# Attention with two layers of experts: the first W2 split in heads 3 to 6, and new places for pads, register loads, gates and the clearing of Q

## The chip, the cores and the metric

The kernel runs on one core of one Trainium2 chip. The metric is the device time of one execution in microseconds (us). Lower is better.

## The reference

```
x = attention(q, k, v)        # 4 x 8 heads, 1152 keys, head size 64; q is averaged in pairs: 576 queries
x = x as [2304 tokens, 512]
# first experts: a token is computed only if x @ w_skip > 0, otherwise it passes unchanged
e = argmax(x @ w_gate);  g = softmax(x @ w_gate)[e]
y = x + g * (relu(x @ w1[e]) @ w2[e])              # 8 experts, 512 -> 1024 -> 512
# second experts, on all 2304 tokens, with weights of their own
e = argmax(y @ w_gate2); g = softmax(y @ w_gate2)[e] * sigmoid(y @ w_ogate)[e]
out = g * (relu(y @ w1b[e]) @ w2b[e])
```

## The kernel before

Five engines run programs of their own that meet at semaphores: TensorE (PE) multiplies and transposes, VectorE (DVE), ScalarE (ACT) and GpSimd (POOL) do the rest, SyncE (SP) issues loads. Each engine takes its instructions in order. All orders are written out by hand.

**Attention** goes over 32 heads, `body(h)` for h = -2 to 32, on every engine. In body(h) TensorE makes the scores of head h (L553, L554), 15 blocks of a first product for head h + 1 of which VectorE takes the maxima (L540; `block_max`, L997), the weighted sums of head h - 1 (`weighted`, L570), and transposes K and Q of head h + 2 (L491). Nine times a head ScalarE makes exponentials (`exps`, L816), and GpSimd adds them up (L439, L442). At the end of body(h) VectorE runs `negate_max(h + 1)` and `divide(h - 1)`: den, rden, tmpL (L1016), the rows of x (L1021) and the logits (L1025). `weighted(h, 0)`, near the head of TensorE's body(h + 1), waits for the tmpL of divide(h - 1), because it writes to the bank of PSUM that tmpL is read from.

**Routing.** After each batch of 8 heads VectorE picks an expert for each token in 18 route steps (`route_step`): steps 0 to 7 choose the experts, 8 to 10 turn ranks from TensorE (`ranks_of_batch`) into positions, 11 to 16 make the gates, 17 writes `posu`. For the first three batches the steps are strewn over body(9) and body(10), body(17) and body(18), body(25) and body(26). For the last one they run in a row after the last head. GpSimd then scatters the rows into the buffer `xs` in DRAM (L448), sorted by expert.

**Experts.** Tokens are read back in tiles of 128 rows (L395, a ring of four). Each expert's last tile may be short, so behind every expert's rows a pad of 128 rows is written first (`pad_regions`, L321, eight per layer, each after a register load of the expert's count). Products are made in two parts for accuracy: W2 is split into a high part W2H (`w2_high` on ScalarE, L788, four chunks) and a low part W2L = W2R - W2H (`w2_low` on VectorE, L1173, four chunks), and the hidden activations into hTh and hTl (L1180). Per tile TensorE runs `up` (L706, 64 products), transposes the next tile (L491), then `down`: hTh with W2H and W2L (L719, L720), hTl with W2H (L723), in two parts. In every tile VectorE copies the next tile first, then makes the low parts of the next expert's W2, then hTl. ScalarE issues the loads of W1 and W2 (2 MB each); the ones of expert 2 are issued once tile 0 is transposed. The first layer's tiles are routed on the way out for the second layer (`tile_route`), and at its end the tables are made anew (`make_tables`). m is 0 for the first layer and 1 for the second.

Of the kernel before, what the change touches and what calls it, by code (L numbers as in the profile page):

```python
# [5 lines left out]
def attention_moe_moe(nc, q, k, v, w_skip, w_gate1, w1a, w2a, w_gate2, w_ogate, w1b, w2b, out):  # L6
# [13 lines left out]
    PN = 128  # L20
# [44 lines left out]
    with ctx:  # L65
# [21 lines left out]
        M_O = -(-(M_X + 4 * XRW) // 64) * 64  # L87
        M_L0 = M_O
# [24 lines left out]
        OT = at("OT", M_O, [PN, HQ])  # L113
        SR = D + 1
        ST = at("ST", M_O + 4 * HQ, [SR, HQ])
# [11 lines left out]
        trif = sb("trif", [PN, PN])  # L127
# [9 lines left out]
        assert M_P + 8 * FC * DM + 8 * F <= M_K and M_K + 4 * (DC * F + FC * DM) <= M_A and M_X + 4 * DC * F <= M_O  # L137
        assert 2 * HQ <= FC * DM
# [34 lines left out]
        gsel = sb("gsel", [OP, NT])  # L173
# [7 lines left out]
        idx_i = sb("idx_i", [OP, NT], i32)  # L181
        idx_f = sb("idx_f", [OP, NT])
        rev_i = sb("rev_i", [PN, E], i32)
        base_i = sb("base_i", [PN, NR], i32)
        tileno_i = sb("tileno_i", [1, TAB], i32)
# [9 lines left out]
        basef = sb("basef", [1, NR + 1])  # L195
# [15 lines left out]
        tpos = sb("tpos", [PN, 1])  # L211
# [70 lines left out]
        rt_R, rt_rank = sem("rt_R"), sem("rt_rank")  # L282
# [40 lines left out]
        WCH = 4  # L323
        WF = FC // WCH
# [5 lines left out]
        def _(sp):  # L330
# [158 lines left out]
        def _(pe):  # L489
# [121 lines left out]
            def ranks_of_batch(b):  # L611


                pe.wait_ge(rt_R, b + 1)
# [162 lines left out]
        def _(act):  # L777
# [6 lines left out]
            def w2_high(m, w):  # L784

                for c in range(WCH):
# [59 lines left out]
            def body(h):  # L846
# [46 lines left out]
            for m in range(2):  # L893
                pad_regions(act, m, range(E // 2, E))
# [3 lines left out]
                if m == 0:  # L898
                    act.wait_ge(out_done, NH)
                    act.wait_ge(w_lo[0], 1)  # L900
                    load_w2(2)
                    for u in range(2):
                        act.wait_ge(rt_scat[u], 16 * TB * (B // 2))
# [392 lines left out]
```

## Time and profile before

| | |
|---|---|
| three timed runs | 1258.02, 1255.83, 1257.56 us; median 1257.56 |
| profiled execution | 1266.61 us; span of the instructions 1264.8 us |
| mean granted TensorE clock | 0.952 of full speed (2.4 GHz) |
| busy: TensorE, VectorE, ScalarE, GpSimd | 1128.5, 762.5, 545.0, 435.6 us |
| share of TensorE, VectorE, ScalarE, GpSimd in the span | 89, 60, 43, 34% |
| DMA | 132.57 MB, 105 GB/s on average |

Busy shares are averages over stages that differ: attention runs up to 684.4 us, the first experts from 705.9 to 938 us, the second ones from 949.6 us to the end. How long an instruction waits, and for whom, stands in the rows of the section after the next.

### The profile page before, as it was taken

The numbers are of one execution on the slowest core, as the hardware profiler recorded it, in microseconds if no ns is written. First come the engines' busy times: TensorE is split into PE (matmuls) and PEld (weight loads), VectorE is DVE, ScalarE is ACT, GpSimd is POOL, SyncE is SP. The second block draws the span as 40 slices with busy tenths as digits, with TensorE's granted clock in tenths as the row PEclk, the third lists the DMA queues.
The fourth block names the chain that finished last, engine by engine and source line by source line (L and its number), as shares of the span: only waits on it lengthen the run. The fifth ranks groups of instructions, "written<-read, shape, count | busy, mean of one in ns | idle before, by whom it ended". The sixth has DMA issues, their size and how long they took to land.

```text
span 1264.8 us, 21764 instructions
## 1 busy us (share of the span) xinstructions
PE 1128.5 (89%) x7630; PEld 923.3 (73%) x7630; DVE 762.5 (60%) x1710; ACT 545.0 (43%) x945; POOL 435.6 (34%) x335
## 2 busy tenths in 40 slices
PE   6899998889898889988994699999949999999996
PEld 4666676666665666756673699999938999999996
DVE  6565666566667566675655377667654555656551
ACT  2455554445554455443543344444414334443420
POOL 0566555476565666546665100000000000000000
PEclk9799998899999999998998799999978999999998
DMA  4162222132222322223115671318485427141100
GB/s 117 47 190 66 66 58 66 38 97 65 66 50 64 86 66 65 58 57 85 29 30 200 231 276 41 134 59 291 169 319 185 139 85 277 50 159 50 33 17 13
DMA packets 74396, 132.57 MB, mean 105 GB/s; under 512 B 11040, under 2 KB 29472, under 8 KB 74320
## 3 DMA queue, kind: packets, MB, share of 16 engines
q10 hardware_dynamic: 26240, 69.22, 15.2%
q1 hardware_dynamic: 43424, 50.58, 14.8%
q0 software_dynamic: 4656, 11.79, 2.7%
q8 instruction: 44, 0.72, 0.2%
q14 instruction: 32, 0.26, 0.1%
HBM read 106.12 MB, written 19.24 MB: 99 GB/s over the span
## 4 chain that ended last, share of the span: by engine, by line
PE 79%; DVE 13%; ACT 3%; issue 3%; DMA 1%; SPq 1%; POOL 0%; POOLq 0%; another core or an unknown queue 0%; DVEq 0%; ACTq 0%
PE PS L706 22%; PE PS L570 9%; PE PS L491 9%; DVE mx L997 6%; PE PS L553 6%; PE PS L540 6%; PE PS L719 6%; PE PS L720 6%; PE PS L723 6%; PE PS L554 5%; DVE KA L980 2%; DVE KA L977 2%; ACT arena_p L816 1%; PE PS L583 1%; PE PS L607 1%
## 5 line engine op out<-in xcount | busy, mean ns | idle before, releaser
L442 POOL TENSOR_TENSOR arena_a<-arena_a,arena_p 128x576 f32<-128x576 f32 x224 | 323.3, 1443 | 163.6 <-ACT arena_p L816 149.7
L997 DVE TENSOR_REDUCE mx<-PS 128x1 f32<-128x384 f32 (+1 forms) x480 | 250.8, 550 | 146.6 <-PE PS L540 142.4
L706 PE MATMUL PS<-moe,W 128*128 128x128 f32 x2432 | 282.9, 278 | 1.5 <-ACT moe L897 1.5
L706 PEld LDWEIGHTS PS<-moe,W 128*128 128x128 f32 x2432 | 280.0, 194 | 4.0 <-ACT moe L897 2.3
L816 ACT ACTIVATE arena_p<-PS 128x576 f32<-128x576 f32 x288 | 187.3, 651 | 220.1 <-PE PS L554 211.3
L553 PE MATMUL PS<-QHT,KA 128*128 128x288 f32 x576 | 194.2, 340 | 0.4 <-ACT QLT L827 0.4
L540 PE MATMUL PS<-KA,QHT 128*128 128x384 f32 (+1 forms) x480 | 179.0, 376 | 11.2 <-DVE mx L997 10.6
L570 PE MATMUL PS<-arena_p,arena_a 128*64 128x288 f32 x1152 | 170.8, 435 | 7.2 <-DVE R L1065 6.1
L554 PE MATMUL PS<-QLT,KB 65*128 65x288 f32 x576 | 174.3, 306 | 0.0
L1173 DVE TENSOR_TENSOR W2L<-W2R,W2H 128x1024 fp32r<-128x1024 f32 x148 | 171.0, 1217 | 0.7 <-ACT W2H L788 0.7
L788 ACT CAST W2H<-W2R 128x1024 fp32r<-128x1024 f32 x148 | 144.0, 1047 | 46.0 <-PE PS L723 41.3
L491 PE MATMUL PS<-ident,arena_a 128*128 128x128 f32 (+4 forms) x480 | 97.0, 302 | 60.9 <-DVE KA L983 38.2
L491 PEld LDWEIGHTS PS<-ident,arena_a 128*128 128x128 f32 (+4 forms) x480 | 57.7, 146 | 114.8 <-issue 78.4
L919 ACT ACTIVATE hTh<-PS 128x512 fp32r<-128x512 f32 x76 | 45.3, 597 | 195.2 <-PE PS L706 195.2
L553 PEld LDWEIGHTS PS<-QHT,KA 128*128 128x128 f32 x576 | 114.7, 199 | 19.1 <-issue 16.0
L570 PEld LDWEIGHTS PS<-arena_p,arena_a 128*64 128x64 f32 x1152 | 79.2, 143 | 64.0 <-issue 27.3
L481 POOL DMA_INDIRECT out<-moe,oidx x23 | 22.8, 991 | 294.9 <-DVE moe L1262 294.9
L719 PE MATMUL PS<-W2H,hTh 128*128 128x512 f32 x304 | 123.5, 406 | 0.0
L720 PE MATMUL PS<-W2L,hTh 128*128 128x512 f32 x304 | 119.1, 392 | 0.0
L540 PEld LDWEIGHTS PS<-KA,QHT 128*128 128x128 f32 (+1 forms) x480 | 90.7, 190 | 35.6 <-DVE mx L997 31.0
L554 PEld LDWEIGHTS PS<-QLT,KB 65*128 65x128 f32 x576 | 114.0, 198 | 0.0
L464 POOL DMA_INDIRECT xs<-moe,tpu x16 | 15.7, 981 | 225.5 <-DVE tpu L1219 225.5
(171 smaller groups left out, 1145.7 us busy)
## 6 DMA issues: line engine op xcount, KB each, us to landing
W<-in_moe_w ACTq DMA_DIRECT2D x16, 2048.0 KB, 14.3
W2R<-in_moe_w ACTq DMA_DIRECT2D x16, 2048.0 KB
moe<-xs SPq DMA_DIRECT2D x40, 258.0 KB, 4.3
arena_a<-in_k SPq DMA_DIRECT2D x32, 288.0 KB, 2.9
arena_a<-in_v SPq DMA_DIRECT2D x32, 288.0 KB, 2.8
KB<-KA SPq DMA_DIRECT2D x32, 288.0 KB, 3.1
arena_a<-in_q SPq DMA_DIRECT2D x32, 256.0 KB, 3.1
xs<-padrow ACTq DMA_DIRECT2D x8, 258.0 KB, 3.7
```

The costliest lines, as they stand in the source:

```text
L442: nc.gpsimd.tensor_tensor(Acc[u], Acc[u], P[u][:, t, :], ALU.add).then_inc(acc_step, 1)
L491: return nc.tensor.transpose(o, i, ident[0:n, 0:n])
L540: nc.tensor.matmul(PS[0:n, MXB + b % 2, 0:KB_], QHT[g % 3][:, t * PN:t * PN + n], KA[g % 3][:, c * KB_:(c + 1) * KB_], start=True, stop=Tr ...
L553: nc.tensor.matmul(o, KA[g % 3][:, t * PN:(t + 1) * PN], QHT[g % 3][:, cols], start=True, stop=False)
L554: last = nc.tensor.matmul(o, KB[u][:, t * PN:(t + 1) * PN], QLT[u][:, cols], start=False, stop=True)
L570: last = nc.tensor.matmul(PS[64 * half:64 * half + D, OB, 0:HQ], Vt[u][:, t, :], P[u][:, t, half * HQ:(half + 1) * HQ], start=(t == 0), st ...
L706: last = nc.tensor.matmul(PS[:, HB + f // 4, (f % 4) * PN:(f % 4 + 1) * PN], W1[s][:, d, f * PN:(f + 1) * PN], xT[:, d, :], start=(d == 0) ...
L719: nc.tensor.matmul(PS[:, YB, 0:DM], hTh[:, f, :], W2H[s][:, f, :], start=(f == 0), stop=False)
L720: nc.tensor.matmul(PS[:, YB, 0:DM], hTh[:, f, :], W2L[s][:, f, :], start=False, stop=False)
L816: nc.scalar.activation(P[u][:, t, :].rearrange("p (a c) -> p a c", a=2), PS[:, b:b + 2, 0:HQ], ACT.Exp, scale=SCALE).then_inc(exp_done, 1)
L997: vec.reduce_max(mx3[0:n, t, c:c + 1], PS[0:n, MXB + b % 2, 0:KB_], AX.X).then_inc(pr_max, 1)
L1173: ins = vec.tensor_tensor(W2L[s][:, f, :], W2R[s][:, f, :], W2H[s][:, f, :].bitcast(f32), ALU.subtract)
```

## The change

Six edits go together.

1. **The first W2.** ScalarE's four high parts of the first expert's W2, made after the last head's exponentials, and VectorE's four low parts, made behind the tables of the first layer, are now made one at a time in heads 3, 4, 5 and 6 (`SPLIT_IN`). To make room, the tiles OT and ST get memory of their own (they lay where W2L is), and some constants move to where W2H will be.
2. **Pads.** SP issued the pads of experts 0 to 3 and ScalarE those of 4 to 7. Now SP issues pad 0, then the first tile, then pads 5 to 7, and ScalarE 1 to 4. All pads are still waited for ahead of the second tile.
3. **Register loads.** SP loads the number of tiles and the first tile's row ahead of the waits for the scatters, no longer behind them.
4. **Gates.** In the last batch's route the gates (steps 11 to 16) come ahead of the ranks (8 to 10), and TensorE's ranks wait for step 5 instead of the first operation of step 6.
5. **Clearing of Q.** VectorE clears only the part of the two Q buffers that no load fills (64 x 128 instead of 128 x 640 elements each).
6. ScalarE waits for the scatters ahead of the load of W2 and not between it and that of W1.

```diff
@@ after the layout
-        OT = at("OT", M_O, [PN, HQ])
+        OT = sb("OT", [PN, HQ])
-        ST = at("ST", M_O + 4 * HQ, [SR, HQ])
+        ST = sb("ST", [SR, HQ])
-        trif = sb("trif", [PN, PN])
+        trif = at("trif", M_H0, [PN, PN])
+        SPLIT_IN = [3, 4, 5, 6]
@@ SP
             for m in range(2):
-                pad_regions(sp, m, range(E // 2))
+                pad_regions(sp, m, range(1))
                 sp.wait_ge(tables[m], 1)
+                tiles = sp.value_load(tend_i[m][0:1, E - 1:E], min_val=E, max_val=MAXT)
+                first = sp.value_load(row_i[m][0:1, 0:1], min_val=0, max_val=NR * RS - PN)
                 if m == 0:
                     for u in range(2):
                         sp.wait_ge(rt_scat[u], 16 * TB * (B // 2))
                 else:
                     sp.wait_ge(ob_free, 1)
                 sp.wait_ge(pad_first[m], 16)
-                tiles = sp.value_load(tend_i[m][0:1, E - 1:E], min_val=E, max_val=MAXT)
+                sp.dma_start(xring[:, 0:ROW], xs[ds(first, PN), :]).then_inc(x_in[m], 16)
+                pad_regions(sp, m, range(E // 2 + 1, E))
...
-                for n in range(XR):
-                    if n == 1:
-                        sp.wait_ge(pads[m], 16 * (E - 1))
-                    wait(sp, x_in[m], 16 * n)
+                sp.wait_ge(pads[m], 16 * (E - 1))
+                for n in range(1, XR):
+                    sp.wait_ge(x_in[m], 16 * n)
                     load_x(n, n)
@@ PE
-                pe.wait_ge(rt_R, b + 1)
+                pe.wait_ge(rt_chain, b * RT_CHAIN + 6)
@@ ACT, end of body(h)
                 if h == NH - 1:
                     load_w2(1)
                     load_w1(1)
+                if h in SPLIT_IN:
                     act.wait_ge(w2_in[0], 16)
-                    w2_high(0, 0)
+                    w2_high(0, 0, [SPLIT_IN.index(h)])
...
-                pad_regions(act, m, range(E // 2, E))
+                pad_regions(act, m, range(1, E // 2 + 1))
@@ DVE
-                ins = vec.memset(view["qraw"][u], 0.0)
+                ins = vec.memset(view["qraw"][u][Q_LAST:, (QT - 1) * 2 * D:], 0.0)
...
                 if has(h + 1):
                     negate_max(h + 1)
+                if h in SPLIT_IN:
+                    w2_low(0, 0, 0, [SPLIT_IN.index(h)])
                 if has(h - 1):
                     divide(h - 1)
...
-            for n in range(sum(RT_STEPS)):
-                route_step(B - 1, n)
+            for done, n in enumerate([*range(8), *range(11, 17), 8, 9, 10, 17]):
+                route_step(B - 1, n, done)
...
-            w2_low(0, 0, 0)
```

On VectorE, at the end of body(3), the rows before are these (names are tiles, `mx` the maxima, `arena_x` the rows of x; what is waited for stands in brackets):

```order
L997 TENSOR_REDUCE mx<-PS 64x1 [waits pr_done] x3
L1002 TENSOR_REDUCE arena_a<-mx 128x5 [waits q_lo,pr_max]
L1010 TENSOR_SCALAR den<-PS 96x6 [waits out_done]
L1012 RECIPROCAL rden<-den 96x6 [waits norm]
L1016 TENSOR_TENSOR tmpL<-PS,rden 96x150 [waits norm]
```

and now these, where line numbers are those of the changed kernel:

```order
L996 TENSOR_REDUCE mx<-PS 64x1 [waits pr_done] x3
L1001 TENSOR_REDUCE arena_a<-mx 128x5 [waits q_lo,pr_max]
L1100 TENSOR_TENSOR W2L_70<-W2R_66,W2H_68 128x1024 [waits w_hi0]
L1009 TENSOR_SCALAR den<-PS 96x6 [waits out_done]
L1011 RECIPROCAL rden<-den 96x6 [waits norm]
L1015 TENSOR_TENSOR tmpL<-PS,rden 96x150 [waits norm]
```

A low part, with a wait for ScalarE, has come in between negate_max and divide; the same holds in body(4), body(5) and body(6).

On ScalarE, at the same place, the rows now are these (before, they were the same without the CAST; the ACTIVATE ahead of it is the ninth exponential of head 3, the ones behind it belong to head 4):

```order
L825 CAST QLT_59<-PS 65x384 [waits qlt_done]
L825 CAST QLT_59<-PS 65x192 [waits qlt_done]
L814 ACTIVATE arena_p<-PS 128x576 [waits qk_done]
L786 CAST W2H_68<-W2R_66 128x1024 [waits w2_in0]
L814 ACTIVATE arena_p<-PS 128x576 [waits qk_done,acc_step,pv_done]
```

The high part has come in behind the head's last exponential.

On SP, at the way into the first experts, these rows stood from the last pad to the second tile:

```order
L321 DMA xs<-padrow 128x516
L391 TENSOR_LOAD tend_i [waits rt_scat1,pad_first0,rt_scat0,tables0]
L391 ISA x2
L394 TENSOR_LOAD row_i
L394 ISA x2
L395 ISA
L395 DMA moe<-xs 128x516
L394 TENSOR_LOAD row_i [waits x_in0,pads0]
```

and now, from the one pad on:

```order
L316 DMA xs<-padrow 128x516
L381 TENSOR_LOAD tend_i [waits tables0]
L381 ISA x2
L382 TENSOR_LOAD row_i
L382 ISA x2
L389 ISA [waits pad_first0,rt_scat1,rt_scat0]
L389 DMA moe<-xs 128x516
L315 TENSOR_LOAD cnt_i [waits counts0]
L315 ISA x2
L316 ISA
L316 DMA xs<-padrow 128x516
```

The two loads have gone ahead of the wait for the scatters, and three pads, each with a register load, have come in between the first and the second tile.

## Rows read from the trace of the kernel before

**Rows 1.** The page's chain that ended last, shares of the span by engine.

```profile
PE 79%; DVE 13%; ACT 3%; issue 3%; DMA 1%; SPq 1%; POOL 0%; POOLq 0%; another core or an unknown queue 0%; DVEq 0%; ACTq 0%
```

**Rows 2.** Stretches: length, busy time of each engine, granted clock, DMA share, GB/s.

```profile
core 0: us, PE busy (x) PEld busy (x) DVE busy (x) ACT busy (x) POOL busy (x), PEclk, DMA share, GB/s
106.71:125.82 19.11, 17.47 (x124) 12.87 (x123) 12.24 (x26) 9.96 (x20) 11.60 (x9) 1.00 0.24 63
225.20:253.02 27.82, 22.66 (x130) 16.54 (x130) 16.86 (x38) 10.72 (x22) 11.79 (x9) 0.82 0.17 43
229.60:232.90 3.30, 3.30 (x15) 2.26 (x12) 0.00 (x0) 0.00 (x0) 0.00 (x0) 0.50 0.02 5
558.20:561.60 3.40, 3.40 (x25) 2.51 (x25) 0.80 (x3) 0.44 (x1) 0.00 (x0) 1.00 0.00 0
```

**Rows 3.** The page's groups: low and high parts; busy us, mean ns.

```profile
L1173 DVE TENSOR_TENSOR W2L<-W2R,W2H 128x1024 fp32r<-128x1024 f32 x148 | 171.0, 1217 | 0.7 <-ACT W2H L788 0.7
L788 ACT CAST W2H<-W2R 128x1024 fp32r<-128x1024 f32 x148 | 144.0, 1047 | 46.0 <-PE PS L723 41.3
```

**Rows 4.** Timeline of ScalarE, end of body(4): start us, us.

```profile
125.64 0.65 ACT L816 ACTIVATE arena_p<-PS 128x576 f32<-128x576 f32 x1 [0.35 <-PE PS L554]
```

**Rows 5.** Timeline of VectorE, divide(3) at the end of body(4).

```profile
126.11 0.16 DVE L1010 TENSOR_SCALAR den<-PS 96x6 f32<-96x6 f32 x1 [2.46 <-PE PS L607]
...
126.52 0.31 DVE L1016 TENSOR_TENSOR tmpL<-PS,rden 96x150 f32<-96x150 f32 x1
...
127.22 0.85 DVE L1025 TENSOR_TENSOR L<-L,tmpL 96x150 f32<-96x150 f32 x1
```

**Rows 6.** Timeline of GpSimd there.

```profile
121.81 6.08 POOL L442 TENSOR_TENSOR arena_a<-arena_a,arena_p 128x576 f32<-128x576 f32 x4 [1.80 <-ACT arena_p L816]
```

**Rows 7.** Timeline of TensorE there, weighted(4, 0).

```profile
126.95 1.68 PE L570 MATMUL PS<-arena_p,arena_a 128*64 128x288 f32 x12
```

**Rows 8.** Timeline of TensorE, body(10), weighted(9, 0).

```profile
228.82 2.49 PE L570 MATMUL PS<-arena_p,arena_a 128*64 128x288 f32 x12 [2.04 <-DVE R L1065]
```

**Rows 9.** Timeline of VectorE, last route and low parts of the first W2.

```profile
684.49 0.25 DVE L1065 TENSOR_TENSOR R<-PS,regbase 96x96 f32<-96x96 f32 x1 [0.55 <-PE PS L626]
...
690.75 4.61 DVE L1173 TENSOR_TENSOR W2L<-W2R,W2H 128x1024 fp32r<-128x1024 f32 x4
```

**Rows 10.** Timeline of GpSimd, third and fourth of the last six scatters.

```profile
690.41 0.92 POOL L448 DMA_INDIRECT xs<-arena_x,posu  x1 [0.30 <-issue]
691.63 4.54 POOL L448 DMA_INDIRECT xs<-arena_x,posu  x1 [0.31 <-issue]
```

**Rows 11.** The chain that ended last, 697.3 to 705.9 us: start us, us.

```profile
697.70 3.63 DMA xs<-arena_x,posu
...
702.75 2.57 DMA moe<-xs
```

**Rows 12.** Timelines, way into the second experts: SP's pads, its tiles, VectorE's last table.

```profile
939.62 4.26 SPq L321 DMA_DIRECT2D xs<-padrow  x4
946.25 17.78 SPq L395 DMA_DIRECT2D moe<-xs  x6
...
942.23 0.17 DVE L1163 CAST row_i<-row_f 1x32 int32<-1x32 f32 x1
```

**Rows 13.** Pads' landing; tiles' landing 660 to 740 us; SP's waits 700 to 725 us.

```profile
DMA to landing us min/median/max: 3.6/4.1/4.8
...
moe<-xs SPq DMA_DIRECT2D x7, 258.0 KB, 6.1
...
SPq L394 <- DMA moe<-xs: 14.8, 3, 7.9
```

**Rows 14.** Timeline of TensorE, first L723 of the first and of the second experts.

```profile
719.16 1.08 PE L723 MATMUL PS<-W2H,hTl 128*128 128x512 f32 x4
...
963.41 1.08 PE L723 MATMUL PS<-W2H,hTl 128*128 128x512 f32 x4
```

**Rows 15.** Timeline of VectorE, first microseconds.

```profile
1.01 1.27 DVE L941 MEMSET arena_a<- 128x640 f32 x2 [0.88 <-PEq L1285]
...
5.99 0.69 DVE L977 TENSOR_TENSOR KA<-PS,KA 64x512 fp32r<-64x512 f32 x1
```

More of the change, by code:

```diff
@@ L136, in attention_moe_moe @@
         hTl = at("hTl", M_P + 8 * FC * DM + 4 * F, [PN, FC, PN], f32r)
-        assert M_P + 8 * FC * DM + 8 * F <= M_K and M_K + 4 * (DC * F + FC * DM) <= M_A and M_X + 4 * DC * F <= M_O
-        assert 2 * HQ <= FC * DM
+        assert M_P + 8 * FC * DM + 8 * F <= M_K and M_K + 4 * (DC * F + FC * DM) <= M_A and M_X + 4 * DC * F <= M_L0
         moe = at("moe", M_A, [PN, (XR + 4) * ROW + 2 * DM])
@@ L180, in attention_moe_moe @@
         ring_i = sb("ring_i", [1, TAB], i32)
-        idx_i = sb("idx_i", [OP, NT], i32)
+        idx_i = at("idx_i", M_H0 + 4 * PN, [OP, NT], i32)
         idx_f = sb("idx_f", [OP, NT])
-        rev_i = sb("rev_i", [PN, E], i32)
-        base_i = sb("base_i", [PN, NR], i32)
-        tileno_i = sb("tileno_i", [1, TAB], i32)
+        rev_i = at("rev_i", M_H0 + 8 * PN, [PN, E], i32)
+        base_i = at("base_i", M_H0 + 8 * PN + 64, [PN, NR], i32)
+        tileno_i = at("tileno_i", M_H0 + 8 * PN + 128, [1, TAB], i32)
         cnt = sb("cnt", [1, E])
@@ L782, in load_w2, with w2_high @@
                 act.dma_start(W2R[w % W2S][:, :, :], w2_v[w // E][w % E]).then_inc(w2_in[w % W2S], 16)
-            def w2_high(m, w):
-                for c in range(WCH):
+            def w2_high(m, w, chunks=range(WCH)):
+                for c in chunks:
                     f = slice(c * WF, (c + 1) * WF)
@@ L899, in _ @@
                     act.wait_ge(out_done, NH)
+                    for u in range(2):
+                        act.wait_ge(rt_scat[u], 16 * TB * (B // 2))
                     act.wait_ge(w_lo[0], 1)
                     load_w2(2)
-                    for u in range(2):
-                        act.wait_ge(rt_scat[u], 16 * TB * (B // 2))
                     load_w1(2)
@@ L1055, in route_step @@
                 elif n == 6:
-                    vec.tensor_reduce(Rsum[:, :], R_b.rearrange("p t a e -> p (a e) t"), AX.X,
-                                      ALU.add).then_inc(rt_R, 1)
+                    vec.tensor_reduce(Rsum[:, :], R_b.rearrange("p t a e -> p (a e) t"), AX.X, ALU.add)
                     ins = vec.tensor_tensor(R[:, T, 0, :], gc_b[:, :, 1, :], L[:, T, 1 + 2 * E:NL], ALU.mult)
@@ L1093, in route_step, with w2_low @@
                     ins.then_inc(rt_chain, 1)
+            def w2_low(m, w, before, chunks=range(WCH)):
+                s = w % W2S
+                for c in chunks:
+                    f = slice(c * WF, (c + 1) * WF)
+                    dve.wait_ge(w_hi[m], before + (c + 1))
+                    ins = vec.tensor_tensor(W2L[s][:, f, :], W2R[s][:, f, :], W2H[s][:, f, :].bitcast(f32),
+                                            ALU.subtract)
+                    if c == WCH - 1:
+                        ins.then_inc(w_lo[m], 1)
             def body(h):
@@ L1165, in _ @@
             make_tables(0, PS[0:1, 5, 0:E])
-            def w2_low(m, w, before):
-                s = w % W2S
-                for c in range(WCH):
-                    f = slice(c * WF, (c + 1) * WF)
-                    dve.wait_ge(w_hi[m], before + (c + 1))
-                    ins = vec.tensor_tensor(W2L[s][:, f, :], W2R[s][:, f, :], W2H[s][:, f, :].bitcast(f32),
-                                            ALU.subtract)
-                ins.then_inc(w_lo[m], 1)
             def h_low(m, i, part):
```

15 lines of the change are left out of this document (6 added, 9 removed).

## Prediction

> **What bounds the kernel now.** The page's chain by engine comes first [rows 1]: TensorE makes 79% of it, VectorE 13%. So work hidden behind TensorE costs nothing, and everything that TensorE waits for costs its full length. The stretches say where that is so [rows 2]. A head of attention takes 19.11 us, TensorE busy for 17.47 of them at full clock, with VectorE, ScalarE and GpSimd well under it. A head in which VectorE also routes took 27.82 us. The stretches without TensorE are the three ways in: the first microseconds, 684.4 to 705.9 us (attention to the first experts), and some 934 to 949.6 us (first to second experts). The sum below is made against the profiled execution (span 1264.8 us, its own time 1266.6 us), and the difference is added to the median of the three timed runs, 1257.56 us, which is 0.7% less; 0.7% of the difference is a tenth of a microsecond. A measurement here tells 0.2%, 2.5 us, from no change.
>
> **The first W2 in heads 3 to 6.** Before, ScalarE made the four high parts at the end of attention while TensorE ran the last weighted sums, and VectorE the four low parts at 690.75 us. Now body(h) has one of each for h = 3, 4, 5, 6. The low part (L1173, 1.22 us, [rows 3]) stands on VectorE between negate_max(h+1) and divide(h-1), and waits for its high part (L788, 1.05 us), which stands on ScalarE behind exps(h, 8). I place it in body(4), all heads being alike. ScalarE begins the ninth exponential at 125.64 and ends it at 126.29 [rows 4]; the high part then ends at about 127.3. VectorE could have begun divide(3) at 126.11 [rows 5], but now stands at the low part. At 127.3 GpSimd is in the fourth of four sums that run from 121.81 to 127.89 [rows 6]. L1025, whose two inputs lie in SBUF as the low part's do, began at 127.22 and took 0.85 us [rows 5], so it ended just behind that GpSimd sum. I let the low part wait for it too: it runs from 127.9 and lets divide begin at about 129.05. From the start of divide to the end of tmpL (L1016) is 0.72 us [rows 5], so tmpL ends at 129.8. For that tmpL waits weighted(4, 0), the next thing in TensorE's queue. It began at 126.95 before [rows 7]. TensorE stands for 129.8 - 126.95 = 2.85 us, and nothing in its queue may pass. Without the wait for GpSimd it would be 127.3 + 1.14 + 0.72 - 126.95 = 2.2 us. What follows hangs on TensorE (K's transposes, the copies, the maxima) and slides with it, so I see nothing that gives the time back: four times 2.85 is **11.4 us**, bounds 9 and 11.4.
>
> The trace has this kind of stall. In the head behind a routing head the same L570 stood 2.04 us for VectorE's L1065 [rows 8], and that head is the one of 27.82 us [rows 2]. Its clock tells the rest: the stretch after the stall has a granted clock of 0.50, where TensorE was busy without a gap, so at 1.2 GHz half of 3.4 us is lost, 1.7 us. The same stall in the third batch ends at 558.1, and the stretch behind it stayed at 1.00 [rows 2]. A stall of 2.85 us should lower the clock more readily than one of 2.04: I take three of four, 3 x 1.7 = **5.1 us**. Bounds: none, and two such drops for each stall, 13.6 us.
>
> **Way into the first experts.** (a) In the last route the gates go ahead of the ranks, and TensorE starts ranks two operations earlier. VectorE stood 0.55 us for the rank sums [rows 9]; now gates fill it. The other operations are the same: -0.5 us until posu. (b) The fourth of six row scatters took 4.54 us on GpSimd where the one ahead of it took 0.92 [rows 10]. It began at 691.63 and ended at 696.17, and VectorE's four low parts ran from 690.75 to 695.36 [rows 9]. With the low parts gone I expect 0.92: -3.6 us. (c) The last scatter, issued at 697.70, landed 3.63 us later, and SP issued the first tile at 702.75 [rows 11], 1.42 us after the landing, because two values were loaded from memory in between. Those loads now stand ahead of the wait. Some 0.2 us remain: -1.2 us. The first tile so leaves at 702.75 - 5.3 = 697.45.
>
> (d) What is late next is the second tile. Pads 5, 6 and 7 now stand behind the first tile in SP's queue, and tile 1 waits for all pads. Four pad issues took 4.26 us at the second entry [rows 12], 1.3 us each, so the last leaves at 701.35. A pad lands in 4.1 us (3.6 to 4.8, [rows 13]): 705.45. The register load and issue of tile 1 bring 706.2. By then ScalarE has sent both weight loads (4 MB), as it does once the first tile is transposed. Before, tile 1 went ahead of them. The seven tile loads around there took 6.1 us in the middle, two of them free of the weights, and SP waited 7.9 us for the tile sent with the weights moving [rows 13]. I take 7: tile 1 is there at 713.2. Behind it VectorE copies it (0.43), makes the low part of W2 of expert 1 (4.55 to the next start) and hTl (0.69), 5.8 us with gaps. TensorE needs hTl for L723, at 719.16 before [rows 14], so 713.9 when all is 5.3 earlier. It gets it at 719.0: **+5.1 us**. Bounds: tile 1 in 2.6 us, like one without weights, 708.8 and so +0.7 (0 if the pads are quick too); in 8.2, +6.3. TensorE again stands after a short run, so I add one more drop of the clock, +1.7 us (0 to 3.4). This entry sums to -5.3 + 5.1 + 1.7 = **+1.5 us**, between -5.3 and +4.4.
>
> If the tile and the weights share the engines evenly, (d) is smaller: the tile takes at most twice its free 2.6 us [rows 11], so it is there at 711.4, the stall is 3.3 us and the entry -0.3. The wait of 7.9 us speaks against it, so I keep 7. The Trainium skill, "DMA: Bandwidth & Descriptors", section on queues, rings and completion order, says that it is so: each DMA engine takes turns between the queues that have work for it, a packet at a time.
>
> **Way into the second experts.** Here SP issued four pads in a row from 939.62, then loaded its two values, and the first tile left at 946.25 [rows 12]. Now one pad, and then the wait for the tables, whose last row was written at 942.23 + 0.17 [rows 12]. The two loads take 1.0 to 1.9 us with the pads moving: 943.4 to 944.3. Pad 0 left at 939.62 and lands 3.6 to 4.8 us later, 943.2 to 944.4. I take 944.1: **-2.1 us** (-1.5 to -2.7). The second tile is late here too, but no weights move: pads sent by 948.0, landed 952.1, tile 1 there at 955.6, hTl at 961.4, and L723 needs it at 963.41 - 2.1 = 961.3 [rows 14]. Nothing to pay, and nothing to spare.
>
> **Way into attention.** Clearing Q takes 1.27 us for two [rows 15] and now a tenth of the elements: some 0.3 to 0.4. Q's loads leave 0.9 us earlier, and so does all that follows on VectorE. But L977, at 5.99 [rows 15], also needs K's first copy, which comes no earlier, so I count about half: **-0.5 us** (0 to -0.9). The new places in memory and the constants under W2H cost nothing: same instructions, and nobody waits.
>
> **The sum:** 11.4 + 5.1 + 1.5 - 2.1 - 0.5 = +15.4; 1257.6 + 15.4 = **1273.0 us**.
>
> **The rivals.** *Half of it:* the low part doesn't wait for GpSimd (9.0), the clock never falls, tile 1 is in time (-5.3), -2.1, -0.5: +1.1, 1258.7 us; the mixtures lie between this and 1273. For it speaks that a 2.04 us stall left the clock alone once in three; against it, the 0.85 us of L1025 [rows 5]. 0.16 for cases below 1265. *Faster:* the split costs TensorE nothing. It needs tmpL at 126.95, so a low part that ends before 126.2; that would be so if weighted(h, 0) had other work ahead of it, or the high part ran before exps(h, 8). Then the stalls and all drops of the clock fall away, and with tile 1 half in time (2.5): 1257.6 - 5.3 + 2.5 - 2.1 - 0.5 = 1252.2 us. The order of both queues speaks against it: 0.09. It decides when a head loses under 0.7 us: the entries then give 5.4 us, and 4 x 0.7 leaves the 2.5 us that can be told. *The scatter stays slow:* the 4.54 us came from the pads' traffic and not from the low parts. Then 3.6 us stay in the entry, tile 1 leaves later with no less to pay, and the sum is 1273.0 + 3.6 = 1276.6 us. For it speaks that the scatter begun at 690.41 shared 0.57 us with the first low part and still took 0.92 [rows 10]; against it, that the slow one ended 0.8 us behind the last low part. The Trainium skill, "SBUF — State Buffer", section on who interferes with whom, takes this rival's side: a VectorE operation on two tensors takes only the read side of the port pair it shares with GpSimd, while descriptors need the write side (it marks this as inferred). 0.12.
>
> **How the numbers follow.** The forecast, stalls with some drops of the clock, 1265 to 1281: 0.63 (0.15 of it with tile and weights sharing evenly, 1273.0 - 1.8 = 1271.2 us). Half of it 0.16, scatter 0.12, faster 0.09. The range of 1260 to 1280 leaves out the faster case, the lowest of "half of it", and the highest with double drops. Slower by over 0.2% (above 1260.1) 0.86, within 0.2% 0.05 (from "half of it"), faster 0.09.
>
> **What would show it.** Heads with L570 preceded by an idle of 2 to 3 us at the four ends of body(3) to body(6), and a granted clock of 0.50 behind most of them; a period of 21.5 to 24 us there, 19.1 elsewhere. Six scatters of 0.92 us; first tile sent 16 us or less after the ranks' start, no register load between landing and issue; L1246 waiting for tile 1, and L723 for hTl in the first tile; first tile of the second experts 5.2 us after the last count. I am wrong in the main thing if the four heads keep 19.1 us.

## The result and the profile after

The changed kernel takes **1279.39 us** (median of four runs, 1273.2 to 1283.82) against 1257.79 us of the kernel before, run beside it (1255.83 to 1262.3). The ratio is 1.0163, 95% interval 1.0112 to 1.0214: slower, and the interval leaves open whether by more than 2%. The forecast was 1273.0 us in a range of 1260 to 1280.

The profiled execution of the changed kernel took 1273.2 us, the shortest of its four; that of the kernel before took 1266.61 us, more than any of its timed ones. Executions of one kernel differ here mostly with TensorE's granted clock (the kernel before: mean 0.963 to 0.946, as a rule the lower the longer), which in the profiles falls at other places of attention each time. So two profiles can't simply be subtracted: stretch by stretch they can.

The page after, its chain by engine and the group of the low parts (busy us, mean ns, idle before and its releaser):

```profile
PE 78%; DVE 13%; issue 3%; ACT 3%; DMA 2%; SPq 0%; another core or an unknown queue 0%; POOL 0%; POOLq 0%; DVEq 0%; ACTq 0%
...
L1100 DVE TENSOR_TENSOR W2L<-W2R,W2H 128x1024 fp32r<-128x1024 f32 x148 | 173.4, 1232 | 14.3 <-ACT W2H L786 14.3
```

The shares by engine hardly move [rows 1], but the low parts now find VectorE idle for 14.3 us in all, where it was 0.7 [rows 3]: these are the four waits for a late high part, 3.6 us each. Stretches of the changed kernel, each from the last back_logits of one head to that of the next: the one with the stall at the end of body(3), the one with that at the end of body(4), and, inside it, the time behind the stall (length, busy time by engine, granted clock, DMA share, GB/s):

```profile
106.36:128.22 21.86, 17.50 (x123) 13.00 (x123) 13.35 (x27) 10.79 (x21) 11.56 (x9) 1.00 0.21 54
128.22:151.70 23.48, 19.13 (x124) 13.96 (x123) 13.34 (x27) 10.81 (x21) 11.57 (x9) 0.93 0.20 51
132.75:136.16 3.41, 3.41 (x17) 2.19 (x14) 1.31 (x3) 0.00 (x0) 0.00 (x0) 0.50 0.02 5
```

A head of 19.11 us [rows 2] became one of 21.86 with TensorE's work unchanged at 17.50, or one of 23.48 where the clock was granted at 0.50, 1.2 GHz, for 3.41 us in which TensorE was never idle. The end of body(5) in the timelines of ScalarE, GpSimd, VectorE and TensorE (start us, us):

```profile
151.51 0.65 ACT L814 ACTIVATE arena_p<-PS 128x576 f32<-128x576 f32 x1 [0.35 <-PE PS L552]
152.06 1.04 ACT L786 CAST W2H<-W2R 128x1024 fp32r<-128x1024 f32 x1
...
147.72 6.06 POOL L440 TENSOR_TENSOR arena_a<-arena_a,arena_p 128x576 f32<-128x576 f32 x4 [1.80 <-ACT arena_p L814]
...
153.13 1.73 DVE L1100 TENSOR_TENSOR W2L<-W2R,W2H 128x1024 fp32r<-128x1024 f32 x1 [3.58 <-ACT W2H L786]
...
155.19 0.31 DVE L1015 TENSOR_TENSOR tmpL<-PS,rden 96x150 f32<-96x150 f32 x1
...
155.60 1.21 PE L568 MATMUL PS<-arena_p,arena_a 128*64 128x288 f32 x8 [2.70 <-issue]
```

This is the forecast's first step row for row. The high part starts behind the ninth exponential and ends at 153.10. The low part starts at 153.13, takes 1.73 us where one alone takes 1.22, and ends 1.08 us behind GpSimd's fourth sum (147.72 + 6.06 = 153.78). tmpL ends at 155.50, TensorE goes on at 155.60. Its idle time is put down to "issue", but the row of tmpL, 0.1 us earlier, shows what it waited for. The four stalls are 2.70 to 2.73 us.

The way into the first experts: GpSimd's third to fifth scatter, the chain from the last scatter to hTl, and TensorE's first L721.

```profile
701.20 0.92 POOL L446 DMA_INDIRECT xs<-arena_x,posu  x1 [0.30 <-issue]
702.43 0.92 POOL L446 DMA_INDIRECT xs<-arena_x,posu  x1 [0.30 <-issue]
703.65 0.92 POOL L446 DMA_INDIRECT xs<-arena_x,posu  x1 [0.30 <-issue]
```

```profile
704.88 5.13 DMA xs<-arena_x,posu
710.20 0.39 SPq L389
...
713.61 2.29 DMA xs<-padrow
715.92 0.27 SPq L393
716.63 6.39 DMA moe<-xs
...
728.14 0.61 DVE hTl L1182
```

```profile
728.79 0.51 PE L721 MATMUL PS<-W2H,hTl 128*128 128x512 f32 x1 [1.14 <-DVE hTl L1182]
```

The fourth scatter is issued in 0.92 us and no longer in 4.54 [rows 10]. But the last one, issued at 704.88, lands after 5.13 us and no longer 3.63 [rows 11]. The first tile leaves 0.19 us behind that landing. The second tile leaves behind pads 5 to 7, takes 6.39 us to land, and TensorE stands 1.14 us for what is made from it.

### The profile page after: what moved, and what is told of

It reads as the page before. It is cut to its first block, busy times and chain, and to the rows that moved or that the text cites. A ratio compares the mean times of both kernels' runs of the same rounds, so it can differ in the third digit from the quotient of the medians.

```text
span 1271.4 us, 21763 instructions
## 1 busy us (share of the span) xinstructions
PE 1127.5 (89%) x7630; PEld 923.1 (73%) x7630; DVE 763.7 (60%) x1710; ACT 544.5 (43%) x945; POOL 432.5 (34%) x335
## 4 chain that ended last, share of the span: by engine, by line
PE 78%; DVE 13%; issue 3%; ACT 3%; DMA 2%; SPq 0%; another core or an unknown queue 0%; POOL 0%; POOLq 0%; DVEq 0%; ACTq 0%
PE PS L704 21%; PE PS L568 10%; PE PS L489 9%; PE PS L551 6%; PE PS L538 6%; DVE mx L996 6%; PE PS L717 6%; PE PS L721 6%; PE PS L718 5%; PE PS L552 5%; DVE KA L979 2%; DVE KA L976 2%; ACT arena_p L814 1%; PE PS L581 1%; PE PS L605 1%
## 5 line engine op out<-in xcount | busy, mean ns | idle before, releaser
L1100 DVE TENSOR_TENSOR W2L<-W2R,W2H 128x1024 fp32r<-128x1024 f32 x148 | 173.4, 1232 | 14.3 <-ACT W2H L786 14.3
```

What stands on the lines that cost most here:

```text
L1100: ins = vec.tensor_tensor(W2L[s][:, f, :], W2R[s][:, f, :], W2H[s][:, f, :].bitcast(f32), ALU.subtract)
```

## The experiments

In the table every time comes from the profiled execution of the kernel named. "Behind" means from the last back_logits of attention (679.43 us before, 690.74 after), the point at which the ways in begin. "First L721" is the first product with hTl, whatever its line number in the kernel named. The ratios below come with 95% intervals and can differ by up to 0.2% from the quotient of the two medians beside them.

| kernel | heads 3 to 6, us | fourth scatter | first tile sent, behind | tile 1: sent to copied | first L721 behind (idle ahead) | first tile of the second experts, behind |
|---|---|---|---|---|---|---|
| before | 76.39 | 4.54 | 23.32 | 2.76 | 39.73 | 266.8 |
| after | 90.58 | 0.92 | 19.47 | 6.54 | 38.06 (1.1) | 263.0 |
| e1 no split in heads | 76.34 | 4.53 | 20.71 | 8.61 | 41.43 (2.2) | 267.8 |
| e2 split alone | 93.63 | 0.92 | 23.39 | 2.80 | 40.33 | 267.2 |
| e3 low part a head later | 76.36 | 0.92 | 18.67 | 8.45 | 39.48 (2.2) | 267.8 |
| e3b low part behind divide | 78.47 | 0.92 | 19.06 | 9.00 | 39.91 (2.2) | 268.3 |
| e4 low parts twice | 93.21 | 4.53 | 20.70 | 8.17 | 41.96 (2.2) | 268.9 |
| e5 one-input work instead | 93.69 | 0.92 | 18.86 | 8.53 | 39.37 (2.2) | 267.2 |
| e6 e3, pads as before | 76.37 | 0.92 | 21.55 | 2.71 | 39.51 | 266.6 |
| e9 e3, weights behind tile 1 | 76.38 | 0.92 | 19.10 | 2.84 | 36.89 | 261.8 |
| e10 e9, old clearing of Q | 76.38 | 0.92 | 19.05 | 2.85 | 36.62 | 261.6 |
| e11 e1, weights behind tile 1 | 76.37 | 4.53 | 21.05 | 2.86 | 37.64 | 263.6 |

### What of the change costs: the split, or the ways in

**e1_no_split**: the changed kernel with the high parts back at the end of attention and the low parts behind the tables.

```diff
-                if h in SPLIT_IN:
+                if h == NH - 1:
                     act.wait_ge(w2_in[0], 16)
-                    w2_high(0, 0, [SPLIT_IN.index(h)])
+                    w2_high(0, 0)
...
-                if h in SPLIT_IN:
-                    w2_low(0, 0, 0, [SPLIT_IN.index(h)])
...
             make_tables(0, PS[0:1, 5, 0:E])
+            w2_low(0, 0, 0)
```

> The changed kernel, with the eight operations of the first split of W2 back at the end of attention and behind the tables; the other edits stay. Theory (the split inside the heads is what costs): heads 3 to 6 last 19.1 us like their neighbours, no idle of 2 to 3 us ahead of weighted(h, 0), and the end of attention comes 11 us earlier than in the changed kernel. The low parts again run beside the scatters, so the fourth scatter is 4.5 us again and the 3.6 us of it are lost; gates 0.5, register loads 1.2 and the second way in 2.1 to 3.0 us stay as gains, the late second tile costs 1 to 3. Time 1254 to 1257.5 us, 1 to 3 us under the kernel before. Rival (the ways in cost too, the clock falls for a reason of its own): above 1262 us.

Measured: 1260.44 us against 1261.82, ratio 0.9984 (0.9956 to 1.0012), which can't be told from the kernel before. The heads last 19.1 us, the fourth scatter 4.53. **e2_split_alone** is the other half: the kernel before with the split and its places in memory, and nearly nothing else (what TensorE's ranks wait for, and the place of ScalarE's waits for the scatters, stay as in the changed kernel; posu comes 7.06 us behind the last back_logits, before 7.41).

```diff
-                pad_regions(sp, m, range(1))
+                pad_regions(sp, m, range(E // 2))
...
-                pad_regions(act, m, range(1, E // 2 + 1))
+                pad_regions(act, m, range(E // 2, E))
...
-                ins = vec.memset(view["qraw"][u][Q_LAST:, (QT - 1) * 2 * D:], 0.0)
+                ins = vec.memset(view["qraw"][u], 0.0)
...
-            for done, n in enumerate([*range(8), *range(11, 17), 8, 9, 10, 17]):
-                route_step(B - 1, n, done)
+            for n in range(sum(RT_STEPS)):
+                route_step(B - 1, n)
```

> The kernel before with one part of the change: the split of the first W2 in heads 3 to 6 (with the places in memory that it needs). Pads, register loads, gates and the clearing of Q stand as before. Theory: four stalls of 2.7 us (10.9), 1.5 us more behind each that lowers the clock (2 to 4 of them, 3 to 6 us), the fourth scatter 0.9 in place of 4.5 (-3.6): +10 to +13.5, so 1268 to 1271.5 us, with what the changed kernel has above this being further drops of the clock. Rival (the ways in carry the loss): within 3 us of the kernel before.

Measured: 1275.18 us against 1261.82, ratio 1.0096 (1.0067 to 1.0124). So the split in the heads carries the loss, and the rival that the ways in do falls. All four stalls lowered the clock here (93.63 us for heads 3 to 6, 17.2 more than before). But e2's loss, 0.7 to 1.2%, is at the low end of the changed kernel's, 1.1 to 2.1%, and e1 doesn't show the rest; see the end of the account. What I did not expect is that the quick scatter bought this kernel nothing. Its first tile leaves 23.39 us behind the last back_logits, as before (23.32), though its last scatter was issued 4 us earlier. GpSimd's last scatter, the chain behind it, and the stretch of the transfers (granted clock, DMA share and GB/s at the end):

```profile
706.78 0.92 POOL L444 DMA_INDIRECT xs<-arena_x,posu  x1 [0.30 <-issue]
```

```profile
706.78 7.67 DMA xs<-arena_x,posu
```

```profile
700.50:714.40 13.90, 0.00 (x0) 0.00 (x0) 3.27 (x16) 0.00 (x0) 5.66 (x6) 0.50 0.76 239
```

The last scatter took 7.67 us to land where it took 3.63 [rows 11]: issued earlier, it only takes longer among the eight pads' transfers. The DMA engines are busy for 76% of these 14 us, and the share falls to 0.20 in the 3 us behind them.

### Why the low part stalls TensorE: its late input, or its length

**e3_low_one_head_later** makes each low part at the same place of VectorE's queue one head later, when its high part has long been there. **e3b_low_behind_divide** leaves it in its head, behind divide(h-1).

```diff
# e3
-                if h in SPLIT_IN:
-                    w2_low(0, 0, 0, [SPLIT_IN.index(h)])
+                if h - 1 in SPLIT_IN:
+                    w2_low(0, 0, 0, [SPLIT_IN.index(h - 1)])
# e3b
-                if h in SPLIT_IN:
-                    w2_low(0, 0, 0, [SPLIT_IN.index(h)])
                 if has(h - 1):
                     divide(h - 1)
+                if h in SPLIT_IN:
+                    w2_low(0, 0, 0, [SPLIT_IN.index(h)])
```

> The changed kernel, with each of the four low parts one head later at the same place of VectorE's queue, so that its high part has long been made. If the stall came from the late high part (and from GpSimd, busy at that late time), VectorE runs the low part at about 123.7 us of a head like body(4), where it was free until 126.1: it takes 1.2 us, or 2.3 with the wait for GpSimd's sum, and the stall ahead of weighted(h, 0) falls from 2.7 to 0 to 0.4 us; time 1252 to 1259 us. If it came from the 1.2 us of work on VectorE itself, at any time, about 1.2 us stay in each head and the clock still falls: 1263 to 1270 us.

> The changed kernel, with the low part of each of heads 3 to 6 behind divide(h-1) in VectorE's queue and no longer ahead of it; its high part stays where it is. Theory: nothing that weighted(h, 0) waits for stands behind the low part any more, so the stall of 2.7 us is gone (0 to 0.3) and what comes next on VectorE, the maxima of the next head, has over a microsecond to spare; 1252 to 1259 us. Rival: VectorE is too full in these heads, the copies and maxima behind the low part come late and the stall turns up further on, 1 us or more in a head: 1262 us or more.

Measured: e3 1259.72 us against 1261.82, ratio 0.9966 (0.9937 to 0.9994); e3b 1262.28 against the same 1261.82, 0.9993 (0.9974 to 1.0013). The same work on the same engines costs no head anything in e3. In e3b each head lasts 19.6 us, 0.5 more, and no clock falls in them. Its rival is right in kind and not in size: VectorE's maxima come later behind the low part, and TensorE stands 0.26 and 0.17 us for them, where before it didn't. By its time alone e3b can't be told from the kernel before. VectorE and GpSimd of e3 at the end of a head:

```profile
142.72 2.30 DVE L1100 TENSOR_TENSOR W2L<-W2R,W2H 128x1024 fp32r<-128x1024 f32 x1
145.24 0.16 DVE L1009 TENSOR_SCALAR den<-PS 96x6 f32<-96x6 f32 x1 [0.22 <-PE PS L605]
...
140.97 6.96 POOL L440 TENSOR_TENSOR arena_a<-arena_a,arena_p 128x576 f32<-128x576 f32 x4 [1.81 <-ACT arena_p L814]
```

The low part takes 2.30 us here, longer than in the changed kernel, because it waits for a sum of GpSimd; GpSimd's four sums take 6.96 us and no longer 6.08 [rows 6], one of them waiting for the low part. Neither matters: VectorE is done before TensorE has what divide needs (the 0.22 us of L1009). So neither the length nor the wait for GpSimd makes the stall by itself. The high part behind the last exponential does, with divide queued behind the low part that waits for it. That GpSimd's sum adds 0.5 us to it is read from the durations (1.73 against 1.22) and was not tried by itself.

### What slows the fourth scatter

**e4_low_parts_twice** adds four low parts behind the tables of the changed kernel (they are made twice). **e5_one_input_in_their_place** puts four reductions of the same length there.

```diff
             make_tables(0, PS[0:1, 5, 0:E])
+            for c in range(WCH):
+                f = slice(c * WF, (c + 1) * WF)
+                # e4
+                vec.tensor_tensor(W2L[0][:, f, :], W2R[0][:, f, :], W2H[0][:, f, :].bitcast(f32), ALU.subtract)
+                # e5
+                vec.tensor_reduce(scr[:, c:c + 1], W2R[0][:, f, :].rearrange("p c n -> p (c n)"), AX.X, ALU.max)
```

> The changed kernel, with the four low parts made a second time on VectorE behind the tables (two inputs in SBUF each, 1.22 us); nothing else differs and the result is the same. In the changed kernel the fourth scatter issue takes 0.92 us. If a two-input operation of VectorE keeps GpSimd's issue from going on, it takes some 4.5 us again and ends about 0.8 us behind the last of the four. If the pads' traffic made it long, it stays at 0.92.

> The changed kernel, with four reductions to a maximum over the same 1,024 elements of each partition of W2 behind the tables: VectorE is as busy there as with the low parts, but each has one input in SBUF (their results go nowhere). If the long issue comes from the second input, all six scatters stay at 0.92 to 1.05 us; if any long work on VectorE does it, the fourth takes 4 us or more.

Measured, one execution each: 1276.12 and 1274.54 us. First e4's VectorE and GpSimd, then e5's:

```profile
697.87 4.61 DVE L1180 TENSOR_TENSOR W2L<-W2R,W2H 128x1024 fp32r<-128x1024 f32 x4
...
697.53 0.92 POOL L446 DMA_INDIRECT xs<-arena_x,posu  x1 [0.30 <-issue]
698.75 4.53 POOL L446 DMA_INDIRECT xs<-arena_x,posu  x1 [0.30 <-issue]
```

```profile
697.15 4.58 DVE L1181 TENSOR_REDUCE scr<-W2R 128x1 f32<-128x1024 f32 x4
...
696.81 0.92 POOL L447 DMA_INDIRECT xs<-arena_x,posu  x1 [0.30 <-issue]
698.03 0.92 POOL L447 DMA_INDIRECT xs<-arena_x,posu  x1 [0.30 <-issue]
```

VectorE is busy for 4.6 us at the same place in both. With two inputs in SBUF the scatter takes 4.53 us and ends 0.8 us behind the last of the four; with one input it keeps its 0.92. The pads are the same in both, so the rival that their traffic does it falls, and with it what stood beside it: the Trainium skill, "SBUF — State Buffer", section on who interferes with whom, infers that a two-tensor operation of VectorE leaves the side that GpSimd's descriptors need free. That doesn't hold for this row: the issue was held up. Which side was held no run shows. Nor did the two experiments differ in the inputs alone, as a low part writes 1,024 numbers of each partition and a reduction one. Against the writing speaks a row of the kernel before: L977, which reads PSUM and SBUF and writes 64x512 numbers, ran for 0.68 us inside a scatter that took 0.92 (issued at 259.91). And e4's third scatter, begun 0.34 us ahead of the first of the four, kept its 0.92 with 0.58 us beside it; why that one goes through stays open.

### What the pads and the second tile cost

**e6_pads_as_before** is e3 with four pads each on SP and ScalarE ahead of the first tile. **e9_weights_behind_tile_1** is e3 with the weights of expert 2 sent by SP once tile 1 has landed, ahead of tile 2, and not by ScalarE once the first tile is transposed.

```diff
# e6, against e3
-                pad_regions(sp, m, range(1))
+                pad_regions(sp, m, range(E // 2))
...
-                pad_regions(sp, m, range(E // 2 + 1, E))
...
-                pad_regions(act, m, range(1, E // 2 + 1))
+                pad_regions(act, m, range(E // 2, E))
# e9, against e3
                 for n in range(1, XR):
                     sp.wait_ge(x_in[m], 16 * n)
+                    if m == 0 and n == 2:
+                        sp.wait_ge(out_done, NH)
+                        sp.wait_ge(w_lo[0], 1)
+                        sp.dma_start(W2R[0][:, :, :], w2_v[0][2]).then_inc(w2_in[0], 16)
+                        sp.dma_start(W1[2][:, :, :], w1_v[0][2]).then_inc(w1_in[2], 16)
                     load_x(n, n)
...
                     act.wait_ge(out_done, NH)
-                    for u in range(2):
-                        act.wait_ge(rt_scat[u], 16 * TB * (B // 2))
-                    act.wait_ge(w_lo[0], 1)
-                    load_w2(2)
-                    load_w1(2)
```

> The kernel with the low parts one head later, with four pads each on SP and ScalarE ahead of the first tile as before; the two register loads stay ahead of the wait. Theory: the eight pads and six scatters fill the transfer engines, the last scatter issued 14.1 us behind the last back_logits lands at 22 as in the run with the split alone, so the first tile leaves at 22.2 (18.7 with the pads behind it), and the quick fourth scatter has bought nothing. The second tile is in time (sent ahead of the weights, there in 3 us) and L721 starts 16.2 us behind the first tile, 38.4, with no idle ahead of it (39.5 and 2.2 idle with the pads behind). Time like that with the low parts one head later, within 3 us. Rival (my prediction's terms): the first tile leaves at 18.4, and L721 starts at 34.6: 5 us faster.

> The kernel with the low parts one head later, with the loads of W2 and W1 of expert 2 on SP, between the landing of tile 1 and tile 2, in place of ScalarE behind the first transposed tile. Theory: tile 1, sent at 25.4 us behind the last back_logits, took 8.4 us beside the 4 MB of weights; alone it takes 2.6 to 3, is copied at 28.5, the idle of 2.2 us ahead of L721 and the clock's second drop go, and L721 starts 16.2 us behind the first tile, at 35: 4 to 5 us faster than with the low parts one head later. Rival (the pads still moving make tile 1 late, or TensorE waits for the high and low parts anyway): tile 1 is copied at 32 or later, no gain.

Measured: e6 1256.13 us against 1257.83, ratio 0.9996 (0.9972 to 1.0019); e9 1252.64 against the same, 0.9964 (0.9940 to 0.9988). In e6 the last scatter lands late again:

```profile
683.27 7.21 DMA xs<-arena_x,posu
690.67 2.65 DMA moe<-xs
```

Its first tile leaves at 21.55 us behind: 1.8 earlier than in e2, which is what gates and register loads give (0.5 + 1.2 forecast), and 2.1 to 2.9 later than in the kernels with a quick scatter and three pads behind the tile. I had expected 22.2; my forecast's terms give some 18. Its second tile is in time. What the place of the pads gives the first tile, it takes from the second. The pair shows where: e3's tile 1, the packets by queue between 0.1 and 3.7 us after it was sent, and TensorE; then e9's SP, VectorE and TensorE. In these rows q10 is ScalarE's queue, and SP's, q1, has no line.

```profile
703.71 8.30 DMA moe<-xs
```

```profile
DMA packets 539, 1.10 MB, mean 307 GB/s; under 512 B 0, under 2 KB 0, under 8 KB 539
...
q10 hardware_dynamic: 539, 1.10, 96.8%
```

```profile
717.78 0.79 PE L721 MATMUL PS<-W2H,hTl 128*128 128x512 f32 x1 [2.20 <-DVE hTl L1182]
```

```profile
693.23 0.37 SPq L394 DMA_DIRECT2D moe<-xs  x1
695.94 0.40 SPq L402 DMA_DIRECT2D W2R<-in_moe_w  x1
...
696.08 0.43 DVE L1247 COPY moe<-moe 128x516 f32 x1 [5.85 <-DMA moe<-xs]
696.42 4.63 DVE L1100 TENSOR_TENSOR W2L<-W2R,W2H 128x1024 fp32r<-128x1024 f32 x4
700.96 0.69 DVE L1182 SCALAR_TENSOR_TENSOR hTl<-PS,hTh 128x512 fp32r<-128x512 f32 x1
```

```profile
691.73 10.12 PE L709 MATMUL PS<-moe,W 128*128 128x128 f32 x64 [0.74 <-ACT moe L901]
701.68 1.04 PE L494 MATMUL PS<-ident,moe 128*128 128x128 f32 x8
```

Tile 1 takes 8.30 us beside 4 MB of weights and 2.7 without them (the weights leave behind its landing, 2.71 us after it was sent), with pads 5 to 7 just as close ahead of it. More than half of the loss isn't slow transfer but a late start. In e3 the tile's first packet moves 3.75 us after it was sent, and in those 3.7 us only packets of the weights moved. In e9 the first packet moves after 0.98 us. The tile's 128 packets then take 3.9 us in e3 beside 512 of the weights, and 1.3 us alone. In all six kernels with tile 1 beside the weights the first packet moves after 3.7 to 4.1 us; why it waits no run here shows. In e9 hTl's first half is there at 701.65, before TensorE is through with its transposes. TensorE has no idle time ahead of the first products with hTl, which begin 36.89 us behind the last back_logits, and 39.49 in e3. The clock's second fall, which e1, e3, e3b, e4 and e5 have 39 to 44 us behind, is gone too. The first tile of the second experts leaves 6.0 us earlier than e3's: 2.6 of this was there at the first L721, and 3.4 is what a fall of 6.83 us to half the clock costs e3.

Two prices stay. Tile 2, now sent behind the weights in the same queue, takes 13.1 us to land (11.4 in e10, 14.3 in e11, 6.0 in e3); TensorE stood for it only in e11, 0.68 us. And the first tile leaves 4.2 us earlier than in the kernel before, but L721 begins only 2.8 us earlier. From TensorE's first transpose to L721, first before, then e9, each up to the point where the clock rises and from there:

```profile
705.94:710.80 4.86, 4.12 (x18) 3.73 (x19) 1.51 (x3) 2.45 (x3) 0.00 (x0) 0.50 0.56 142
710.80:719.16 8.36, 8.36 (x69) 8.02 (x67) 5.13 (x6) 4.19 (x7) 0.00 (x0) 1.00 1.03 394
```

```profile
689.91:697.40 7.49, 6.75 (x30) 6.35 (x31) 1.64 (x3) 4.47 (x5) 0.00 (x0) 0.50 0.38 112
697.40:704.41 7.01, 7.01 (x57) 6.67 (x55) 4.94 (x6) 2.16 (x4) 0.00 (x0) 1.00 0.97 336
```

The clock rises 29.9 us behind the last back_logits in e9 and 31.4 before. An earlier first tile meets more of the low clock, which takes back 1.3 us.

By the times, e9 against e6 of the same batch is 3.5 us less at the median, with intervals that overlap; e9 and e3, from two batches, have the same ratio (0.9964 and 0.9966). That e9 is better than e3 is read from the traces.

### The best version, and what the rest is worth

**e10_e9_old_clearing** is e9 with both Q buffers cleared whole, as before the change; **e11_no_split_weights_behind** is e1 with e9's edit.

```diff
# e10
-                ins = vec.memset(view["qraw"][u][Q_LAST:, (QT - 1) * 2 * D:], 0.0)
+                ins = vec.memset(view["qraw"][u], 0.0)
# e11: the diffs of e1 and of e9 together
```

> The kernel with the low parts one head later and the weights behind tile 1, and the clearing of Q as before (both buffers whole). Theory: Q's loads, sent 1 us earlier with the small clearing, land later (5.76 against 5.46), so with the old clearing L977's place in the start goes back from 6.29 to 5.99 and the first products with K (L538) from 11.4 to 11.7 to 11.3: 0.3 us, too little for the clock times to tell; 1252 us in the terms of the last batch, 0.996 of the kernel before. Rival (Q's earlier loads pay somewhere later in the first heads): 1 us or more slower than its pair.

> The changed kernel with the split of W2 back at the end of attention, and the weights of expert 2 behind tile 1. Theory: heads 19.1 us as with the low parts one head later, and tile 1 in time; but the low parts beside the scatters cost again: fourth scatter 4.5, first tile at 20.7 us behind the last back_logits (19.1 without them), L721 at 38.2 to 38.5: 1.6 us slower than its pair with the old clearing, 3 to 4 us faster than the kernel before. Rival (the low parts beside the scatters cost nothing in the end, as the pads hold the scatters back anyway): same time as its pair.

Measured: e10 1252.96 us against 1257.83, ratio 0.9963 (0.9944 to 0.9981); e11 1254.54 against the same, 0.9967 (0.9945 to 0.9990). The times don't tell the two apart, nor e10 from e9. In the traces the low parts beside the scatters cost e11 2.0 us at the first tile and 1.0 at the first L721. The start of VectorE in the changed kernel, and then in e10:

```profile
0.89 0.31 DVE L940 MEMSET arena_a<- 64x128 f32 x2 [0.77 <-PEq L1286]
...
5.76 0.49 DVE L970 TENSOR_TENSOR arena_a<-arena_a 128x320 f32<-128x320 f32 x1 [1.39 <-DMA arena_a<-in_q]
6.29 0.69 DVE L976 TENSOR_TENSOR KA<-PS,KA 64x512 fp32r<-64x512 f32 x1
```

```profile
5.85 0.69 DVE L976 TENSOR_TENSOR KA<-PS,KA 64x512 fp32r<-64x512 f32 x1
```

With the small clearing VectorE stands 1.39 us for Q. The nine traces with it have L970 at 5.18 to 6.54 us, 5.81 on average and eight of them above 5.5; the three with the old one (before, e2, e10) have it at 5.34 to 5.46.

## Why the prediction was right, step by step

**The split in heads 3 to 6** (forecast 11.4 + 5.1 = 16.5). The stalls are 2.70 to 2.73 us, where the forecast had 2.85 with the wait for GpSimd and 2.2 without it; four give 10.9. At 13 of the 16 stalls of after, e2, e4 and e5 the clock fell (two of four in the changed kernel's own profile), each fall costing 1.4 to 1.6 us, and 2.5 the one that lasted twice as long; forecast were three in four at 1.7. Heads 3 to 6 are 14.2 us longer in the changed kernel's profile and 17.2 in e2's. e1 and e2 show that this is the change's loss, e3 that the late high part is the reason.

**Way into the first experts** (forecast +1.5). The sum came out near: from the last back_logits to the first tile of the second experts, the four profiles with the changed ways in and a quick fourth scatter (after, e3, e3b, e5) take 263.0 to 268.3 us, 266.6 on average, against 266.8. This stretch holds the second way in too, and the forecast for both was -0.6. That the sum is near is partly luck, as its terms came out unequally:

- (a) gates before ranks: posu comes 0.5 us sooner behind the last back_logits (6.90, before 7.41). Right.
- (b) "With the low parts gone I expect 0.92: -3.6 us." The duration and its cause are right (e4, e5). The gain is wrong, and this is the step that failed: I took the issue for the path and kept the landing at 3.63 us. e2 and e6 show that the last scatter lands when the DMA engines are through with eight pads and six scatters, whenever it was issued (7.67 and 7.21 us). By itself (b) is worth nothing (e2, 23.39 against 23.32). It is worth 1.2 to 2.0 us only with three of the pads moved away (after against e1, e9 against e11).
- (c) register loads: with (a) 1.8 us in e6 against e2, forecast 1.7. Right.
- (d) the late second tile: forecast 7 us for its landing, +5.1 for L721. It took 6.39 us in the changed kernel's profile, and 8.2 to 9.0 from sending to copying in e1, e3, e3b, e4 and e5. The stall ahead of L721 was 1.1 us in the changed kernel and 2.2 in the others, not 5.1. In the changed kernel three things account for it: the last pad left and landed 2.3 us sooner behind the first tile than forecast (issued 3.4 us behind it and landed in 2.29 us, where I had 3.9 and 4.1), tile 1 landed 0.6 sooner than 7, and TensorE's own work up to L721 took 0.8 us longer at the low clock. I had put the gain of moving pads at nothing and only its price in (d); the move gives the first tile 2.1 to 2.9 us (e6 against after, e3, e3b, e5 and e9), which is most of what (b) was to give. The two errors cancel, so the first tile left 3.9 us earlier (forecast 5.3). The even sharing of the DMA engines that I kept as a case of its own would have it there in 5.2 us at most; every row is above that. The Trainium skill, "DMA: Bandwidth & Descriptors", section on queues, rings and completion order, says that the engines take turns between queues, a packet at a time. That rule alone doesn't give these times: it says nothing of the 3.7 to 4.1 us ahead of the first packet, and in e3 the tile's 128 packets then went beside 512 of the weights.

- The one more drop of the clock (+1.7): the changed kernel's own profile has none there, e1 and e4 have one of 3.41 us, and e3, e3b and e5 one of 6.83 us. That is within the bounds of the term (0 to 3.4).

**Way into the second experts** (-2.1): the first tile leaves 5.81 us behind the last count, before 7.95. Right, and no stall for tile 1 followed. The pads' place gives it, not the register loads: with the loads early and the pads as before (e6) it is 7.93 us, with the pads moved too (e9) 5.67.

**Way into attention** (-0.5): wrong in sign, +0.3 us in the changed kernel's profile, +0.4 on average. I let Q's loads land earlier by half of what they leave earlier. They leave 1.04 us earlier and mostly land later.

**The whole.** The median is 6.4 us above the forecast. Split +17.0 (average of the profiles' last back_logits with the stalls, 689.2 us in four, and without, 672.2 in eight, e3b with its 2 us taken off), ways in and start nothing: that is some +17, and measured were +21.6 with an interval from 14 to 27. e4 and e5, which are the changed kernel with something more, took 18.3 and 16.7 us more than the kernel before beside them, in one execution each. The rest, if there is one, stays open; the runs would have to be many more to tell 4 us of it.

## What to carry to other kernels

Work hidden on an engine with idle time must have its input there when that idle time comes: put the two halves of a split one round apart, not one behind the other in the same round. When an issue gets shorter, look at what its transfer lands behind before you book the gain. Pads, scatters and weights share one set of engines, and the load that is needed next should leave before the big ones, not beside them: in the traces that edit brought the second experts' first tile 6.0 us forward. What then stands behind the big ones must be able to wait 11 to 14 us.

## What the runs showed of the hardware

- Four subtractions on VectorE with two SBUF inputs (4.61 us) held up GpSimd's indirect DMA issue behind them (4.53 in place of 0.92 us, e4), and four reductions with one input (4.58 us) didn't (e5). The two engines also hold each other up the other way: the low part took 2.30 us in place of 1.22 beside a sum of GpSimd (e3).
- Sent 1.04 us earlier, beside the first loads of K, Q's loads let VectorE go on 0.1 to 1.1 us later in eight traces of nine, and 0.3 earlier in one. Why was not tried.
- A 258 KB tile load takes 2.5 to 2.8 us alone, 6.4 to 8.8 when sent behind the start of two 2 MB loads of another queue, and 11.4 to 14.3 behind them in the same queue (e9, e10, e11). Beside the other queue its first packet moved after 3.7 to 4.1 us and not 1.0.
- The clock fell at 13 of 16 stalls of TensorE of 2.7 us (after, e2, e4, e5), and in none of the four heads of e3b, which were 0.5 us longer with no such stall.
